# Attention with two mixtures of experts: logits' shares by four units, tokens split tile by tile, a new order of the opening

## The edit

It has these parts.

- `parts` adds four units' share of the logits at a time (16 matmuls), where it added two; `h_t` holds 5 units, and the products of d with h stand at tiles 5, 9, 17 and 25.
- `x_split` is one buffer; a tile of it is split anew when the tile of the block before has had its last use, at the last unit. TensorE waits for each tile of it.
- In the opening q of the first pair is turned before k; its rows are summed by VectorE; k of the first pair comes in thirds, each with its own load, turn and split. The second pair's q is turned after the first scores. v of a pair comes in one transfer. `q_raw` has another layout.
- Two units of w2 are loaded right behind the first pair's k; six quads are turned and copied among the first maxima's matmuls, into 8 slots more of `wring`, of which 28 serve the ring of 38 later. Unit 5 is loaded in `prefetch`. The turning of w2 begins at quad 6; the rounds stand at quads 20, 25, ... 55.
- In the tail's list the raw weights' place stands before the split weights' places; one buffer of tokens is gone, and two units of `h_t` are a place; three loads are issued among the last loads of w1, the others after them; five spare copies in DRAM.

The diff, cut to its core:

```diff
@@ constants
+TURNED_EARLY = 2
+EARLY_QUADS = 6
-SPARE_UNITS = [3, 5, 6, 8, 9, 10]
+SPARE_UNITS = [5, 6, 7, 8, 9]
@@ attention
+        if (p, r) == (0, 0):
+            mixed = mixed[:1] + [("turn", 1, 1)] + mixed[1:]
-    EARLY = [("turn", 0, 0), ("turn", 0, 1)] + [("nat", 0, n) for n in range(6)] + [("turn", 1, 0)] \
-        + [("nat", 0, n) for n in range(6, EARLY_NATS)] + [("turn", 1, 1)]
+    EARLY_ORDER = [CHUNKS * t + c for c in range(CHUNKS) for t in range(FIRST_TILES)]
+    W2_BEHIND = {2: [0], 4: [1], 6: [2], 8: [3, 4, 5]}
+    EARLY = [("turn", 0, i) for i in range(FIRST_PIECES)] \
+        + [x for i, n in enumerate(EARLY_ORDER) for x in [("nat", 0, n)] + [("w2", 0, m) for m in W2_BEHIND.get(i, [])]] + [("turn", 1, 0)]
...
-            for p in range(2):
-                load_q(p)
-                load_k(p)
+            load_q(0)
+            for c in range(CHUNKS):
+                load_first_k(c)
+            early_w2(sp)
+            load_k(1)
+            load_q(1)
...
+            def turn_w2(i):
+                if i % DK == 0:
+                    pe.wait_ge(w2_in[i // DK], 16)
+                if i >= 2:
+                    pe.wait_ge(w2_kept, i - 1)
+                for j in range(FB):
+                    last = pe.transpose((pv, misc)[i % 2][:, j * P:(j + 1) * P], wring[:, FB * (i // DK) + j, i % DK * P:(i % DK + 1) * P], ident[:, :])
+                last.then_inc(w2_turned, 1)
...
+            pe.wait_ge(w2_kept, EARLY_QUADS)
             turn_max(0, 0)
...
+            dve.wait_ge(q_in[0], 32)
+            dve.tensor_tensor(q_sum[0][:, :, :, :].rearrange("p j a d -> p a j d"), q_raw[0][:, :, :, 0:D], q_raw[0][:, :, :, D:2 * D], ALU.add).then_inc(pooled, 1)
-            pool_q(0)
@@ mixtures
-    LOW = 20
+    LOW = FB * EARLY_UNITS + DK * TURNED_EARLY
-    TURNED = 3
-    G_AT = [5, 9, 13, 17]
+    TURNED = COLS + 1
+    G_AT = [5, 9, 17, 25]
-        x_split = [sb(f"x_split{i}", [P, 2, DK, BT], F32R) for i in range(2)]
+        x_split = sb("x_split", [P, 2, DK, BT], F32R)
...
             + [("slots", four(i), last_user(i)) for i in EARLY_RING] \
+            + [("raw", w1_raw[:, 0:4, :], W1_PIECES - 1)] \
             + [("tiles", split_place(w[0][:, :, :]), TILES - BLOCKS[NB - 1]) for w in (w1_hi, w1_lo)] \
-            + [("raw", w1_raw[:, 0:4, :], W1_PIECES - 1)] \
...
-            EARLY_AT = [PIECES * UNITS * (NB - 1) + n for n in (6, 10, 14, 18, 26)]
+            EARLY_AT = [PIECES * UNITS * (NB - 1) + n for n in (6, 10, 14)]
...
-            MAX_AT, TOP_AT, ROUND_AT = 5, 8, [12 + 6 * i for i in range(ROUNDS)]
-            for i in range(3, STEPS):
+            MAX_AT, TOP_AT, ROUND_AT = 11, 14, [20 + 5 * i for i in range(ROUNDS)]
+            for i in range(FIRST + 3, STEPS):
...
-                if i == 0 and u == 0:
-                    pe.wait_ge(x_low, b + 1)
+                if u == 0:
+                    pe.wait_ge(x_low, T0[b] + i + 1)
...
-                    if pu % 2 == 1 and pi == BLOCKS[pb] - 1:
-                        parts(pb, pu // 2)
+                    if pu % COLS == COLS - 1 and pi == BLOCKS[pb] - 1:
+                        parts(pb, pu // COLS)
...
+            def split_x(b, i):
+                if b >= 1:
+                    act.wait_ge(h_made, N0[b] - BLOCKS[b - 1] + i + 1)
+                for batch, s, rows, o in tokens_of((T0[b] + i) * P, P):
+                    last = act.activation(x_hi[:, :, i * P + o:i * P + o + rows], xraw[:, batch * DK:(batch + 1) * DK, s:s + rows], ACT.Copy)
+                last.then_inc(x_high, 1)
...
                 keep(n)
+                if u == UNITS - 1 and b + 1 < NB:
+                    split_x(b + 1, i)
...
-                if b + 1 < NB and at == 8 * BLOCKS[b]:
-                    split_x(b + 1)
```

More of the change, by code:

```diff
@@ L127, in attention @@
         v_raw = [sb(f"v_raw{i}", [P, 2, KT, D]) for i in range(2)]
-        q_raw = [sb(f"q_raw{i}", [QP, QJ, 2, POOL * D]) for i in range(2)]
+        q_raw = [sb(f"q_raw{i}", [QP, 2, QJ, POOL * D]) for i in range(2)]
         q_sum = [sb(f"q_sum{i}", [QP, QJ, 2, D]) for i in range(2)]
@@ L147, in attention @@
         q_in = [sem(f"q_in{i}") for i in range(2)]
+        first_k_in = [sem(f"first_k_in{i}") for i in range(CHUNKS)]
         consts = sem("consts")
@@ L230, in turn @@
                 to = place("turn", p, i)
-                if i == 0:
-                    pe.wait_ge(k_in[p % 2], 32 * (p // 2 + 1))
+                if p == 0 and i > 0:
+                    pe.wait_ge(first_k_in[i - 1], 32)
+                    for b in range(CT):
+                        last = pe.transpose(to[:, 0, b * P:(b + 1) * P], k_raw[0][:, CT * (i - 1) + b, :, :].rearrange("p a d -> p (a d)"), ident[:, :])
+                elif p > 0 and i == 0:
+                    pe.wait_ge(k_in[p % 2], 32 * ((p + 1) // 2))
                     for b in range(KB):
@@ L799, in _ @@
                 load_w1(p)
-            for u in range(EARLY_UNITS, UNITS):
+            for u in range(EARLY_UNITS + EARLY_QUADS // DK, UNITS):
                 load_w2(u)
@@ L896, in gate_tile @@
                 return last
-            turn_w2(0)
-            turn_w2(1)
-            turn_w2(2)
+            FIRST = EARLY_QUADS
+            for i in range(FIRST, FIRST + 3):
+                turn_w2(i)
             pe.wait_ge(gate_kept, 1)
@@ L943, in hidden @@
                     for m, (a, w) in enumerate(((x_hi, hi), (x_hi, lo), (x_lo, hi))):
-                        last = pe.matmul(h_ps[n % 3][:, :], a[b % 2][:, k, toks], w[:, k, :], start=(k == 0 and m == 0), stop=(k == DK - 1 and m == 2))
+                        last = pe.matmul(h_ps[n % 3][:, :], a[:, k, toks], w[:, k, :], start=(k == 0 and m == 0), stop=(k == DK - 1 and m == 2))
                 last.then_inc(h_made, 1)
@@ L955, in turn, with parts @@
                 last.then_inc(t_made, 1)
-            def parts(b, pair):
+            def parts(b, quad):
                 m = BLOCKS[b] * P
-                pe.wait_ge(t_kept, unit_tiles(b, 2 * pair + 1))
-                if pair == 0 and b >= 1:
+                units = range(COLS * quad, COLS * (quad + 1))
+                pe.wait_ge(t_kept, unit_tiles(b, units[-1]))
+                if quad == 0 and b >= 1:
                     pe.wait_ge(z_kept, b)
-                for u in (2 * pair, 2 * pair + 1):
+                for u in units:
                     for j in range(FB):
@@ L1025, in _ @@
             turn(TILES - 1)
[L1026 removed]
+            parts(NB - 1, QUADS - 1)
             logits(NB - 1)
```

150 lines of the change are left out of this document (91 added, 59 removed).

## What the kernel has to compute

```
# attention: batch 4, 8 heads, 1152 keys, head size 64
q_pool = mean of neighbouring pairs of q rows        # 576 rows a head
attn   = softmax(q_pool @ k.T / sqrt(64)); o = attn @ v
x      = o of the heads side by side                 # 2304 tokens x 512
# first mixture (dense): 8 experts, 512 -> 1024 -> 512
P = exp(x @ w_gate - max)
8 times: P /= row sums + 1e-9; P /= column sums + 1e-9; P *= 2304 / 8
y = sum over e of P[:, e] * (relu(x @ w1[e]) @ w2[e])
# second mixture (soft slots): 8 experts x 4 slots
logits = y @ phi                                     # 2304 x 32
d = softmax over tokens (columns) ; c = softmax over slots (rows)
slot_in = d.T @ y ; slot_out[e] = relu(slot_in[e] @ s_w1[e]) @ s_w2[e]
out = c @ slot_out
```

## The kernel as it stood

| what | value |
|---|---|
| median of the three runs | 1835.84 us (1832.44 to 1836.49) |
| the profiled execution | 1837.53 us |
| its span in the trace | 1835.7 us |
| TensorE busy | 1788.5 us |
| VectorE busy | 1014.1 us |
| ScalarE busy | 780.7 us |
| GpSimd busy | 427.5 us |
| HBM read | 252.84 MB |

### Profiler output for the unedited kernel

The page is one execution under the profiler, slowest core; times in us unless marked ns, Lnnn a source line. Parts: engine busy times, 40 slices in busy tenths (PEclk is TensorE's granted clock), DMA queues, the critical chain, the costliest instruction groups (busy, mean ns, idle before and its releaser), DMA issues.

```text
span 1835.7 us, 30979 instructions
## 1 busy us (share of the span) xinstructions
PE 1788.5 (97%) x12845; PEld 1293.0 (70%) x12845; DVE 1014.1 (55%) x1280; ACT 780.7 (43%) x1145; POOL 427.5 (23%) x319
## 2 busy tenths in 40 slices
PE   6999999999999999999999999999999999999887
PEld 5777677777766677777777777777777777777342
DVE  5667677776655455555555555555555555554211
ACT  2444444444446544444444444444444444444101
POOL 3677778777770000000000000000000000000000
PEclk9999999999999999999999999999999999999876
DMA  9513122131006444444444444444444434555997
GB/s 289 135 40 78 40 64 54 40 79 40 16 13 207 171 150 148 130 141 146 137 140 140 134 150 137 138 147 130 149 138 133 154 127 142 180 183 181 366 387 280
DMA packets 179291, 259.57 MB, mean 141 GB/s; under 512 B 47056, under 2 KB 65488, under 8 KB 178384
## 3 DMA queue, kind: packets, MB, share of 16 engines
q1 hardware_dynamic: 179152, 257.59, 44.2%
HBM read 252.84 MB, written 11.01 MB: 144 GB/s over the span
## 4 chain that ended last, share of the span: by engine, by line
PE 63%; DMA 2%; ACT 1%; SPq 1%; DVE 1%; issue 0%
PE ring L944 43%; PE ring L954 7%; PE ring L965 4%; PE pv L1000 3%; DMA wring<-in_moe_w_dram 2%; PE ring L856 1%; SPq L830 1%; PE ring L1110 1%; PE ring L867 1%; PE ring L1051 1%; DMA xraw<-in_moe_w_dram 1%; PE ring L1000 1%; DVE w_lo L1232 0%; ACT w_hi L1127 0%; PE ring L1074 0%; ACT hring L1134 0%
## 5 line engine op out<-in xcount | busy, mean ns | idle before, releaser
L944 PE MATMUL ring<-w_hi,x_split 128*128 128x512 f32 x2304 | 791.5, 405 | 2.2 <-DVE w_lo L1232 2.2
L944 PEld LDWEIGHTS ring<-w_hi,x_split 128*128 128x128 f32 x2304 | 432.7, 188 | 125.6 <-issue 36.2
L944 PE MATMUL ring<-w_lo,x_split 128*128 128x512 f32 x1152 | 449.8, 390 | 0.0
L1232 DVE TENSOR_TENSOR w_lo<-w_raw,w_hi 128x1024 fp32r<-128x1024 f32 x288 | 352.5, 1224 | 149.5 <-ACT w_hi L1127 149.5
L1274 DVE COPY h_t<-ring 128x512 f32<-128x512 f32 x288 | 199.1, 691 | 276.9 <-PE ring L954 276.9
L502 POOL TENSOR_TENSOR acc<-acc,pt 128x576 f32<-128x576 f32 x217 | 307.3, 1416 | 74.2 <-ACT pt L378 60.9
L1127 ACT ACTIVATE w_hi<-w_raw 128x1024 fp32r<-128x1024 f32 x288 | 302.5, 1050 | 0.0
L439 DVE TENSOR_REDUCE neg_part<-ring 116x2 f32<-116x768 f32 (+1 forms) x240 | 223.1, 947 | 104.9 <-PE ring L277 100.6
L378 ACT ACTIVATE pt<-ring 128x576 f32<-128x576 f32 x288 | 182.0, 651 | 225.8 <-PE ring L294 225.8
L1171 ACT ACTIVATE wring<-ring,pw 128x512 f32<-128x512 f32 x160 | 110.2, 689 | 323.4 <-PE ring L944 323.4
L944 PEld LDWEIGHTS ring<-w_lo,x_split 128*128 128x128 f32 x1152 | 217.4, 189 | 37.8
(11 more groups left out here) (190 smaller groups left out, 1827.9 us busy)
## 6 DMA issues: line engine op xcount, KB each, us to landing
w_raw<-in_moe_w_dram SPq DMA_DIRECT2D x288, 512.0 KB, 3.3
wring<-in_moe_w_dram SPq DMA_DIRECT2D x31, 1024.0 KB, 9.8
xraw<-in_moe_w_dram SPq DMA_DIRECT2D x12, 1024.0 KB, 14.3
hring<-in_moe_w_dram SPq DMA_DIRECT2D x12, 1024.0 KB, 14.5
q_raw<-in_q_dram SPq DMA_DIRECT2D x32, 288.0 KB, 5.3
k_raw<-in_k_dram SPq DMA_DIRECT2D x32, 288.0 KB, 6.6
v_raw<-in_v_dram SPq DMA_DIRECT2D x32, 288.0 KB, 3.2
spare<-in_moe_w_dram SPq DMA_DIRECT2D x6, 1024.0 KB, 16.3
```

The lines of the kernel that those rows point to most:

```text
L944: last = pe.matmul(h_ps[n % 3][:, :], a[b % 2][:, k, toks], w[:, k, :], start=(k == 0 and m == 0), stop=(k == DK - 1 and m == 2))
L1232: dve.tensor_tensor(w1_lo[v % 2][:, 2 * c:2 * c + 2, :], w1_raw[:, 2 * (p % RAWS):2 * (p % RAWS) + 2, :], w1_hi[v % 2][:, 2 * c:2 * c + 2, ...
```

## Expected

TensorE, busy for 97% of the span, was taken as the bound, DMA in the tail. Terms -9.2 + 2.0 - 3.6 - 6.4 - 0.3 = -17.5 from 1837.5, less 1.7 for the median, gave 1818.3 us, range 1810 to 1828.

## Measured

Change in run time: -0.66%.

The changed kernel runs in 1821.94 us, the median of five runs (1821.04 to 1822.3); the kernel before, beside it on the same chip, in 1833.24 us (1830.88 to 1836.49). The ratio is 0.9934, 95% interval 0.992 to 0.9949: 11.3 us are gained, where 17.5 were forecast from the profiled execution. The profiled execution of the changed kernel took 1822.04 us (span 1820.2), that of before 1837.53 (1835.7), so the two profiles differ by 15.5 us. The kernel before spreads over some 6 us from run to run, and its profile lies at the slow end; the changed one spreads over 1.3 us.

What follows compares the result with a forecast made beforehand.

Steps and rivals of the forecast that it cites:

- the edges: Between blocks: tokens split once into one buffer make TensorE start late, 0.25 us at each of 8 edges, +2.0 us.
- the opening: Start of attention: q turned first and k in thirds bring the first scores from 27.95 to 21.5 us, -6.4 us.
- Shares by four units: In the mixture's blocks: 27 fewer islands of logit shares, each saving 0.34 us of entering and leaving, -9.2 us.
- Rival C: In the blocks: the cost is per two units, so fewer islands give nothing; 1827.5 us, chance 0.07.
- the lock: VectorE instructions with two SBUF inputs and GpSimd ones reading SBUF exclude each other; w_lo would wait at every edge.
- rival D: At every block edge w_lo waits for GpSimd's subtraction: 8 x 0.45 = 3.6 us instead of 2.0; 1819.9 us, chance 0.12.
- The six quads: Turning of the second weights: six quads made early save 2.9 us and a 1.19 us wait; -3.6 us in sum.
- Rival B: In the opening, loads or a low clock hold the front, which gives only 2 us; 1822.7 us, chance 0.16.
- The tail: At the end: last island and earlier raw load against one buffer less and later shares, mostly hidden behind DMA; -0.3 us.
- theory A: An experiment's expectation for the tail: the raw place at its old position leaves DMA idle 2 us more, 2 us slower.
- The median: Whole run: the median lies 1.7 us below the profiled 1837.53 us, so 1.7 us came off the forecast.
- Rival E: At block edges TensorE waits 1.5 us and the clock falls, 25.6 us in place of 2.0; 1841.9 us, chance 0.03.

Runs made afterwards that it cites:

- c1_pairs: Changed kernel with the shares of the logits made by two units again instead of four; 1831.67 us, ratio 0.998 to the kernel before.
- c2_pairs_two_x: Kernel of c1_pairs with tokens split half a block ahead into a second x buffer again, h_t of three units; 1829.44 us, ratio 0.9968 to the kernel before.
- c3_no_early_quads: Changed kernel without the six early quads, all 64 turned after attention; 1825.43 us, ratio 0.9944 to the kernel before.
- c7_pair_first: Changed kernel with k and q of the second pair loaded before the two units of w2; 1828.19 us, ratio 0.9966 to the kernel before.
- c5_max_first: Changed kernel with the first maxima turned before the next pair's k, not behind it; 1822.49 us, ratio 0.9935 to the kernel before.
- c8_raw_later: Changed kernel with the raw weights' place behind the split weights' places in the tail's loads, as before; 1823.05 us, ratio 0.994 to the kernel before.

## Afterwards

### Why the prediction was right, and where it was off

1821.94 lies in the range of 1810 to 1828, 3.6 us above the number; the sign was right, and so was the mechanism but for two terms, the edges and the opening. Term by term, in the profiles, against forecast:

- **Shares by four units:** -9.2 forecast for 27 islands. 0.99 a block is 0.33 an island against 0.34, and in c1_pairs the blocks together are 9.1 us slower. Right. Rival C, a cost per pair of units, would have made c1_pairs as fast as the changed kernel; it is refuted.
- **Edges:** +2.0 forecast, 0.25 each. 0.40 a block was measured (c2_pairs_two_x), +3.1 for eight. This term was sized too small. I had ScalarE's extra 0.52 us of x make TensorE 0.1 late, and doubted the lock. The chain at 719.17 shows both: w_hi delayed by the piece of x, and w_lo lengthened by 0.25 (0.38 in block 2). That was rival D's mechanism, at somewhat under its price of 0.45: TensorE is 0.35 late, 0.57 in block 2. The 1.34 of the earlier trace rows, which I held against the lock, was the same lock at a smaller overlap: 0.12 longer for 0.27 us of it, the same 0.14 less as everywhere.
- **The six quads:** -3.6 forecast, -3.7 measured in the profile (56.3 to 52.5 us), -3.3 against the second profile of the kernel before (55.8), 3.2 by c3_no_early_quads. Right. The claim that they fit into TensorE's waits was not: the first of them holds up the fourth maximum by 0.91 us, a part of the opening's miss, though no cost is left at the end of attention. And it hung on their loads standing ahead of the next pair's, as c7_pair_first shows.
- **The opening:** -6.4 forecast, -5.7 at the turning of w2. The scores came at 23.64, not 21.5: this is the step that failed. I took "2.1 later" from the kernel before for the way from the ninth maximum to the scores; TensorE's turn of the next k and ScalarE's split of it (1.02 us) now stand on that way. Without them (c5_max_first) the scores come only 1.1 earlier. And VectorE's maxima ended 1.3 later than nine times 0.94 from 10.9: 0.5 by their start, 0.9 by the first quad on TensorE. The clock gave some back: 1.00 at 28 to 32 us, where half of that was the forecast. Rival B, that the loads of the next pair hold the front, is refuted: at the scores no load was waited for, and with the next pair's loads ahead (c7_pair_first) it is 6.2 us slower. Another 1.4 us were gained between the scores and the turning of w2, where the sum had nothing (the clock against the later turn of q); that is as much as executions of one code vary by there.
- **The tail:** -0.3 forecast, +0.25 in the profiles. The forecast and this lie within what one tail varies by: 3 us between two executions of the kernel before, of which 1.5 are the clock in the output's matmuls. So nothing of it is shown, except that the order of the raw place is worth less than theory A's 2 us (c8_raw_later). That the sum came near it is luck.
- **The median:** I took 1.7 us off for the profile's distance from the median of three runs. The four later sets of the kernel before (9 to 15 runs) had medians of 1833.84 to 1835.05, 2.5 to 3.7 below the profiled 1837.53, and the five runs of the result 4.3 below it; the changed kernel's own profile, 1822.04, is at its median. So of the 15.5 us between the profiles 2.5 to 4.3 belong to the kernel before's execution, not to the change. The second profile, 3.7 below the first, shows where such a difference lies: most of it in the tail.

Forecast -17.5, profiles -15.5: 0.9 of the difference is from the blocks, where the edges cost 1.1 more and the rest gave 0.2 more, 0.7 from the opening and 0.5 from the tail, less 0.1 for the quads. The other 1.7 of the 3.6 is what I had taken off for the median, where the changed kernel has its profile at its median. Rival E's fall of the clock at the edges did not come: TensorE is 0.35 to 0.57 late there, not 1.5. Nor does a wait bring a fall by its length alone: the kernel before waits 2.1 us for acc at the end of attention, and 560 to 564 us still read 1.00 in its first profile.

### What to carry to other kernels

When tiles of another shape interrupt a run of matmuls, count the interruptions, not the instructions: here each cost 0.33 us, and 28 fewer of them gave 9.1 us, against 3.1 that the one buffer of tokens took back. When work moves to an engine's queue just ahead of a hand-over, look at what else that queue owes at that moment; moving the later half of w1 ahead of the tile gave back the 0.35 us an edge that the x buffer cost and an older 0.38 at tile 4. And take the profiled execution's distance from the median as a term with a range of its own, by the spread of the runs.

### What was not expected of the hardware

- Two subtractions, one on VectorE and one on GpSimd, hold each other up whichever starts first, and the one that starts second is longer by the overlap of the two recorded spans less 0.14 us: 0.25 for 0.39 us and 0.12 for 0.27 on VectorE's side, 0.53 for 0.67 on GpSimd's. A cast on VectorE of 0.17 us took 1.37 at 37.79 in the changed kernel too, beside GpSimd's sum of q at 37.31 (1.81 us), the pair of the earlier trace rows: 1.20 longer for 1.33 of overlap. After it TensorE waited, and the clock did not fall this time.
- After the same wait of 2.1 us at 552 the granted clock fell to 1.2 GHz at once, later, or not at all, in three kernels with the same code there; and the same program read 0.50 at other places in two executions. What it costs depends on who bounds the stretch in which it falls: 1.5 us at 556 to 560, nothing at 564 to 568, and 1.5 to 2.1 us where it is still low when the output's 36 matmuls begin.
